# Hand-overs of the first and the last attention pair reworked, with identity turns in TensorE's waits

## The edit

- The first pair's keys and queries are loaded by two engines' queues, and two small coefficient loads that stood ahead of them come later. The three turns of the first pair write to three PSUM buffers instead of one, without a wait for the copies in between; the queries are copied by VectorE instead of ScalarE.
- Of the global rows, all but the last pair's part of the last batch are loaded back from DRAM before the last pair ends. That last part goes from `og_sb` straight into the tile, and is turned, copied and multiplied by itself. The wait for the store moves to those who read the whole of x.
- Thirteen fills of routing tables move from VectorE's start to GpSimd; the three operations on token numbers stay on VectorE and move to the end of the first pair.
- `keep_warm` turns the identity into a PSUM buffer that nobody reads: 14 and 6 times around the first turns, in each digit of the first round, between its later steps, and 97 times after the list is written.
- VectorE starts the second round (`round_begin(dve, 1)` and its first compare) before the first expert's weight and row splits instead of behind them.

The diff, without most of its unchanged lines, the new semaphore, and eleven of the thirteen fills removed from VectorE:

```diff
@@ -275,8 +276,8 @@
-        def load_qk(sp, n, par):
-            for dst, src in ((kn, k_l), (qn, q_l)):
+        def load_qk(sp, n, par, which=((kn, k_l), (qn, q_l))):
+            for dst, src in which:
                 for h in range(2):
@@ -308,9 +309,11 @@
             for n in range(2):
-                load_qk(sp, n, n)
                 if n == 0:
+                    load_qk(sp, 0, 0, ((kn, k_l),))
                     load_global(sp, 0)
+                else:
+                    load_qk(sp, n, n)
                 load_v(sp, n, n)
@@ -318,6 +321,8 @@
                         sp.dma_start(wg2[rows, :, h * E:(h + 1) * E], gates[rows, :, :]).then_inc(s_wgate, 16)
+            sp.dma_start(coef[:, 0:4], ra.partition_broadcast(P)).then_inc(s_coef, 16)
+            sp.dma_start(coef[:, 4:6], rb.partition_broadcast(P)).then_inc(s_coef, 16)
@@ -337,6 +342,11 @@
+                if last == PAIRS - 1:
+                    sp.wait_ge(s_ogst[0], 16 * (PAIRS // 2) + 1)
+                    for b in range(B):
+                        cols = DM if b < B - 1 else DM - P
+                        sp.dma_start(xg[b * SG:(b + 1) * SG, 0:cols], x_dram[b * S:b * S + SG, 0:cols]).then_inc(s_xg, 16)
                 sp.wait_ge(s_o, n + 2)
@@ -345,14 +355,18 @@
             both_parities(sp, body)
+            sp.wait_ge(s_og, PAIRS + 1)
+            for h in range(2):
+                sp.dma_start(xg[(B - 1) * SG:B * SG, DM - P + h * D:DM - P + (h + 1) * D], og_sb[1][h * SG:(h + 1) * SG, :])\
+                    .then_inc(s_xglast, 16)
             send_global(PAIRS - 1, 1)
-            for par in range(2):
-                sp.wait_ge(s_ogst[par], 16 * (PAIRS // 2) + 1)
-            for b in range(B):
-                sp.dma_start(xg[b * SG:(b + 1) * SG, :], x_dram[b * S:b * S + SG, :]).then_inc(s_xg, 16)
+
+        def keep_warm(count, home):
+            for _ in range(count):
+                nc.tensor.transpose(home[:, 0:P], identf[:, :], identf[:, :])
         def attention_pe(pe):
-            def turn(par, kind, loaded, use, given):
+            def turn(par, kind, loaded, use, given, home=pX):
@@ -365,9 +379,9 @@
                     for i in range(NI):
-                        last = nc.tensor.transpose(pX[:, i * P:(i + 1) * P], src[:, i, :], identf[:, :])
+                        last = nc.tensor.transpose(home[:, i * P:(i + 1) * P], src[:, i, :], identf[:, :])
                 else:
-                    last = nc.tensor.transpose(pX[:, 0:P], kqgn[:, 2 * par:2 * par + 2, :], identf[:, :])
+                    last = nc.tensor.transpose(home[:, 0:P], kqgn[:, 2 * par:2 * par + 2, :], identf[:, :])
                 last.then_inc(s_xp, 1)
@@ -413,10 +427,12 @@
             pe.wait_ge(s_ident, 3)
+            keep_warm(14, pS)
             pe.wait_ge(s_mask, 6)
...
             for kind in range(3):
-                turn(0, kind, 1, kind, 1)
+                turn(0, kind, 1, 0, 1, (pX, pO, pT[1])[kind])
+            keep_warm(6, pS)
             pe.wait_ge(s_xe, 3)
@@ -482,12 +498,18 @@
             for c in range(HP):
-                t = nc.tensor.transpose(pX[:, c * P:(c + 1) * P], xg[:, c * P:(c + 1) * P], identf[:, :])
-            t.then_inc(s_gxt, 1)
+                if c == HP - 1:
+                    pe.wait_ge(s_xglast, 32)
+                home = pX[:, c * P:(c + 1) * P] if c < HP - 1 else pT[0][:, 0:P]
+                t = nc.tensor.transpose(home, xg[:, c * P:(c + 1) * P], identf[:, :])
+                if c >= HP - 2:
+                    t.then_inc(s_gxt, 1)
             pe.wait_ge(s_gxe, 1)
...
             for c in range(HP):
+                if c == HP - 1:
+                    pe.wait_ge(s_gxe, 2)
                 t = nc.tensor.matmul(pO[:, 0:E], xT_tile[:, c * P:(c + 1) * P], wg_sb[:, c, :], start=c == 0, stop=c == HP - 1)
@@ -529,7 +551,6 @@
             keys(0, 0)
-            queries(0, 1)
             for i in range(2):
@@ -554,16 +575,18 @@
             act.wait_ge(s_gxt, 1)
-            copy(xT_tile[:, :], pX[:, :]).then_inc(s_gxe, 1)
+            copy(xT_tile[:, 0:DM - P], pX[:, 0:DM - P]).then_inc(s_gxe, 1)
+            act.wait_ge(s_gxt, 2)
+            copy(xT_tile[:, DM - P:DM], pT[0][:, 0:P]).then_inc(s_gxe, 1)
...
-            def globals_(par, use):
+            def globals_(par, use, home=pX):
                 dve.wait_ge(s_xp, use + 1)
-                copy(kT[par][:, :, P:P + SG], pX[:, 0:SG].unsqueeze(1).to_broadcast([P, NI, SG]))
-                nc.vector.tensor_scalar(qgT[par][0:D, 0, :], pX[0:D, SG:2 * SG], SCALE, None, ALU.mult)
-                nc.vector.tensor_scalar(qgT[par][D:P, 1, :], pX[D:P, SG:2 * SG], SCALE, None, ALU.mult).then_inc(s_xe, 1)
+                copy(kT[par][:, :, P:P + SG], home[:, 0:SG].unsqueeze(1).to_broadcast([P, NI, SG]))
+                nc.vector.tensor_scalar(qgT[par][0:D, 0, :], home[0:D, SG:2 * SG], SCALE, None, ALU.mult)
+                nc.vector.tensor_scalar(qgT[par][D:P, 1, :], home[D:P, SG:2 * SG], SCALE, None, ALU.mult).then_inc(s_xe, 1)
@@ -586,7 +609,9 @@
             dve.wait_ge(s_zero, ZEROS)
-            globals_(0, 2)
+            dve.wait_ge(s_xp, 2)
+            nc.vector.tensor_scalar(qT[0][:, :], pO[:, :], SCALE, None, ALU.mult).then_inc(s_xe, 1)
+            globals_(0, 2, pT[1])
             for i in range(2):
@@ -634,6 +659,8 @@
                 nc.vector.tensor_tensor(tiles, lgtile[:, :, :], tiles, ALU.add).then_inc(s_lgsum, 1)
+                if first(n):
+                    routing_setup_dve(dve)
             both_parities(dve, body)
@@ -751,7 +778,7 @@
         HALF = 10
-        CONSTS = 12
+        CONSTS = 25
@@ -775,8 +802,23 @@
-
-        TSETUP = 16
+            pool.wait_ge(s_const, 12)
+            nc.gpsimd.memset(fresh_e[:, :, :], 1.0).then_inc(s_const, 1)
+            nc.gpsimd.memset(fresh_t[:, :, :], 1.0).then_inc(s_const, 1)
+            pool.wait_ge(s_const, 14)
+            nc.gpsimd.memset(fresh_e[:, :, 0:1], 0.0).then_inc(s_const, 1)
+            nc.gpsimd.memset(fresh_t[:, :, 0:1], 0.0).then_inc(s_const, 1)
+            nc.gpsimd.memset(y[:, :], 0.0).then_inc(s_const, 1)
+            nc.gpsimd.memset(won[:, :, :, :], 0.0).then_inc(s_const, 1)
+            nc.gpsimd.memset(owner[:, :, :], 0.0).then_inc(s_const, 1)
+            nc.gpsimd.memset(room[:, :], float(CAP)).then_inc(s_const, 1)
+            nc.gpsimd.memset(closed[:, :], 0.0).then_inc(s_const, 1)
+            nc.gpsimd.memset(done[:, :], 0.0).then_inc(s_const, 1)
+            nc.gpsimd.memset(room8[:, :], float(CAP)).then_inc(s_const, 1)
+            nc.gpsimd.memset(need8[:, :], float(CAP)).then_inc(s_const, 1)
+            nc.gpsimd.memset(whole[:, NSUB:NSUB + 1], 0.0).then_inc(s_const, 1)
+
+        TSETUP = 3
@@ -790,19 +832,6 @@
             link(nc.vector.tensor_copy(ids[:, :, :], idbits[:, :, :]))
-            link(nc.vector.memset(fresh_e[:, :, :], 1.0))
...
-            link(nc.vector.memset(whole[:, NSUB:NSUB + 1], 0.0))
             assert step[0] == TSETUP
@@ -991,6 +1020,7 @@
             dve.wait_ge(s_lo, 2 * NPART * CUTS)
+            dve.wait_ge(s_const, CONSTS)
             round_begin(dve, 0)
@@ -1041,11 +1071,17 @@
             for j in range(ND):
+                keep_warm(28 if j == 0 else 8, pS)
                 count_choices(pe, 0, j)
+                keep_warm(2, pS)
                 any_enough(pe, 0, j)
+            keep_warm(12, pS)
             sum_taken(pe, 0)
+            keep_warm(28, pS)
             members_before(pe, 0)
+            keep_warm(20, pS)
             list_members(pe, 0)
+            keep_warm(97, pS)
@@ -1066,6 +1102,8 @@
             sp.wait_ge(s_xst[1], 16 * (PAIRS // 2) + 1)
+            for par in range(2):
+                sp.wait_ge(s_ogst[par], 16 * (PAIRS // 2) + 1)
             sp.wait_ge(s_kept, 16 * NPART)
@@ -1116,6 +1154,8 @@
             pool.wait_ge(s_xst[1], 16 * (PAIRS // 2) + 1)
+            for par in range(2):
+                pool.wait_ge(s_ogst[par], 16 * (PAIRS // 2) + 1)
             pool.dma_start(wout_hi[:, :, :], rows).then_inc(s_hi, 16)
@@ -1522,6 +1562,8 @@
+            round_begin(dve, 1)
+            compare(dve, 1, 0)
             for n in range(2):
@@ -1532,8 +1574,6 @@
                 split_h(j)
-            round_begin(dve, 1)
-            compare(dve, 1, 0)
             w1_low(dve, 4, 0)
@@ -1718,8 +1758,6 @@
         def _(sp):
-            sp.dma_start(coef[:, 0:4], ra.partition_broadcast(P)).then_inc(s_coef, 16)
-            sp.dma_start(coef[:, 4:6], rb.partition_broadcast(P)).then_inc(s_coef, 16)
             attention_sp(sp)
@@ -1734,6 +1772,7 @@
         def _(act):
+            load_qk(act, 0, 0, ((qn, q_l),))
             act.preload_act_table_set("natural_log_exp_and_others")
@@ -1741,7 +1780,6 @@
             setup_dve(dve)
-            routing_setup_dve(dve)
             attention_dve(dve)
```

More of the change, by code:

```diff
@@ L207, in routed_ffn @@
         s_xg = sem("s_xg")
+        s_xglast = sem("s_xglast")
         s_gxt = sem("s_gxt")
```

## The computation

```python
# 1. attention over 4 x 8 heads: 32 global rows see all keys, 512 local rows see the globals and a window of 32
k_all, v_all = concat([k_g, k_l]), concat([v_g, v_l])
out_g = softmax(scale * q_g @ k_all.T) @ v_all
s_ll = where(abs(i - j) <= 32, scale * q_l @ k_l.T, -1e9)
out_l = softmax(concat([scale * q_l @ k_g.T, s_ll])) @ concat([v_g, v_l])
x = concat([out_g, out_l])                      # 2304 tokens x 512
# 2. each token goes to one of 8 experts, 288 places each, best logit first
for idx in argsort(-(x @ w_gate).flatten()):
    tok, e = idx // 8, idx % 8
    if assigned[tok] < 0 and counts[e] < 288:
        assigned[tok] = e; counts[e] += 1
out[mask_e] = relu(x[mask_e] @ w1[e]) @ w2[e]    # for each expert e
# 3. a dense layer with a rational function of four and two coefficients
h = out @ w_in
g = (a0 + a1*h + a2*h^2 + a3*h^3) / (1 + |b0|*|h| + |b1|*h^2 + 1e-6)
return g @ w_out
```

## The kernel as it stood

| What | before |
|---|---|
| median of 3 runs (lowest, highest) | 960.1 us (959.39, 960.1) |
| the profiled execution's own time, and its span | 960.45 us, 958.4 us |
| TensorE busy, VectorE busy | 855.8 us (89%), 780.2 us (81%) |
| ScalarE busy, GpSimd busy | 496.4 us (52%), 167.2 us (17%) |
| chain that ended last: TensorE, VectorE, issue, DMA | 62%, 20%, 8%, 4% |
| TensorE busy in tenths, slices 8 to 13 of 40 | 9 3 2 5 9 9 |
| clock granted to TensorE in tenths, the same slices | 9 6 5 6 9 9 |

### One profiled run, no edit

One profiled execution on the slowest core, in us unless ns is written; L12 is line 12 of the kernel. 1 busy time (PEld: TensorE's weight loads), 2 busy tenths in 40 slices (PEclk: granted clock), 3 DMA queues, 4 the chain that ended last, 5 costly groups with the idle time before them and its releaser, 6 DMA issues.

```text
span 958.4 us, 22353 instructions
## 1 busy us (share of the span) xinstructions
PE 855.8 (89%) x7748; PEld 789.6 (82%) x7748; DVE 780.2 (81%) x2081; ACT 496.4 (52%) x1092; POOL 167.2 (17%) x186
## 2 busy tenths in 40 slices
PE   5999999932599999999999999999999999999894
PEld 3777777721589989998998899899989988999894
DVE  4777777746589988989898899889898988996683
ACT  3667666600237723862573377238525732772662
POOL 2233334441002020102102010201021020103001
PEclk9999999965699999999999999999999999999998
DMA  5665667669123032003301220320033012203000
GB/s 107 174 152 151 153 185 208 179 225 304 47 83 95 1 112 88 23 0 111 111 0 45 94 83 0 111 88 23 1 110 111 0 57 95 70 0 103 9 1 24
DMA packets 117614, 84.64 MB, mean 88 GB/s; under 512 B 77136, under 2 KB 101712, under 8 KB 117456
## 3 DMA queue, kind: packets, MB, share of 16 engines
q1 hardware_dynamic: 101824, 58.51, 21.4%
q0 software_dynamic: 15760, 25.75, 9.2%
HBM read 71.08 MB, written 13.11 MB: 88 GB/s over the span
## 4 chain that ended last, share of the span: by engine, by line
PE 62%; DVE 20%; issue 8%; DMA 4%; ACT 3%; SPq 1%; POOL 1%; DVEq 1%; ACTq 0%; POOLq 0%
PE pS L1289 11%; PE pS L1291 9%; PE pS L1290 9%; PE pT L1289 3%; PE pT L1290 3%; PE pT L1291 3%; PE pS L376 2%; PE pO L1013 2%; DVE g_lo L1560 2%; PE pX L368 2%; DMA qn<-in_q_l 2%; PE pO L396 2%; PE pS L444 2%; DVE ge L879 2%; DVE num L1581 1%
## 5 line engine op out<-in xcount | busy, mean ns | idle before, releaser
L1289 PE MATMUL pS<-x_hi,win_hi 128*128 128x272 f32 x512 | 150.0, 293 | 3.7 <-DVE x_lo L1555 3.0
L1291 PE MATMUL pS<-x_hi,win_lo 128*128 128x272 f32 x512 | 148.2, 289 | 0.0
L1290 PE MATMUL pS<-x_lo,win_hi 128*128 128x272 f32 x512 | 147.5, 288 | 0.0
L1708 POOL DMA_INDIRECT out<-orow,number x32 | 45.1, 1411 | 382.8 <-DVE orow L1672 333.0
L1289 PEld LDWEIGHTS pS<-x_hi,win_hi 128*128 128x128 f32 x512 | 96.4, 188 | 6.1 <-DVE x_lo L1555 4.5
L1290 PEld LDWEIGHTS pS<-x_lo,win_hi 128*128 128x128 f32 x512 | 96.4, 188 | 0.0
L1291 PEld LDWEIGHTS pS<-x_hi,win_lo 128*128 128x128 f32 x512 | 96.3, 188 | 0.0
L1289 PE MATMUL pT<-g_hi,wout_hi 128*128 128x272 f32 x256 | 75.4, 295 | 16.0 <-DVE g_lo L1560 16.0
L1289 PE MATMUL pS<-x_hi,w_hi 128*128 128x272 f32 x256 | 81.5, 318 | 0.6 <-DVE w_lo L1225 0.6
L1683 POOL DMA_INDIRECT xrow<-x_rows,number_next x32 | 38.2, 1193 | 243.3 <-DVE number_next L986 206.9
L1434 ACT ACTIVATE h_hi<-pS 128x272 fp32r<-128x272 f32 x64 | 25.4, 397 | 104.7 <-PE pS L1291 104.5
(11 more groups left out here) (251 smaller groups left out, 2652.2 us busy)
## 6 DMA issues: line engine op xcount, KB each, us to landing
w_raw<-in_moe_w SPq DMA_DIRECT2D x64, 512.0 KB, 4.7
kn<-in_k_l SPq DMA_DIRECT2D x32, 128.0 KB, 2.5
qn<-in_q_l SPq DMA_DIRECT2D x32, 128.0 KB, 2.9
vn<-in_v_l SPq DMA_DIRECT2D x16, 256.0 KB, 3.9
x_rows<-o_sb SPq DMA_DIRECT2D x16, 256.0 KB, 2.3
stage<-in_moe_w_in POOLq DMA_DIRECT2D x8, 512.0 KB, 5.1
stage<-in_moe_w_out POOLq DMA_DIRECT2D x8, 512.0 KB, 4.9
wout_low<-stage_lo POOLq DMA_DIRECT2D x8, 512.0 KB, 3.1
```

Source lines behind the costliest of these rows:

```text
L1289: nc.tensor.matmul(dst, hi, x_hi, start=start, stop=False)
L1290: nc.tensor.matmul(dst, hi, x_lo, start=False, stop=False)
L1291: return nc.tensor.matmul(dst, lo, x_hi, start=False, stop=stop)
L1708: nc.gpsimd.indirect_dma_start(out, bass.IndirectOffsetOnAxis(number[:, s:s + 1].bitcast(U32), 0), orow[s][:, :], None).then_inc(s_send, 16)
```

## A guess before measuring

The prediction took hand-overs between single steps, where TensorE idles, as what the change shortens, with the experts unchanged: 960.1 - 2.8 - 4.1 - 2.6 - 5.0 = 945.6 us, in 8 of 10 cases between 941.0 and 950.5.

## Measured

Run time went up by 1.4%.

The change made the kernel slower: 974.35 us (median of 4 runs, 973.99 to 974.92) against 960.03 us before (4 runs, 959.39 to 960.1), a ratio of 1.0141 with a 95% interval from 1.0125 to 1.0158. The forecast was 945.6 us.

A forecast was written before the change was run, and what follows sets the result against it.

The forecast's parts named there:

- The experts behind are the same work: Passes behind the first expert: the change shortens only hand-overs where TensorE idles, so these were put at no change.
- What the change shortens: Hand-overs between single steps where TensorE idles: savings there should reach the end, 2.8, 4.1, 2.6 and 5.0 us.
- the first pair: Kernel start: earlier loads from two queues and turns without copies between save 2.8 us, three added token operations included.
- from the last pair's end to the first round: Gate's last part: one 32-row transfer is worth about 6 us, but VectorE's wait for GpSimd's split allows 4.1 us.
- the first round, to the list: Six counts, six sums and the list save about 2.6 us at full clock, if identity turns fit VectorE's steps.
- the first gather: Wait for the first expert's rows: no saving of its own; the second round was to run during it.
- the first expert: Second round run during the gather saves 3.2 us, the clock gives some 2 more: 5 us.
- The limits named for the first pair and for the start of the round: Second pair's loads leave only about 2 us earlier; GpSimd's last split ends at 202.03 us, allowing 4.1 us at most.
- The way to a slower time: Clock stays at half during identity turns: 97 take 26.7 us, outlast the gather's 11 us; some 963 us, slower 0.03.

## Looking back

### Why the prediction was wrong

The main cause: the change moved VectorE's loop over experts to a place in its code from which each branch back waits for code to be transferred. At the head of the third pass VectorE idles 1.62 and then 2.05 us, TensorE waits 2.81 instead of 1.11 us for the comparison there, and the granted clock of TensorE is at 0.50 for the 6.8 us behind it (3.4 or 6.8 us in each pass). A pass, from one expert's read-out to the next, takes 92.26 instead of 87.50 us, and the six passes with a branch back lose 28.5 us. Six instructions that only count, put ahead of the loop of the changed kernel, bring the passes back to 87.52 us and the kernel to 947.4 us, close to the forecast 945.6; the routing tables set by GpSimd, put alone into the kernel before, slow it to 988.8 us.

**"The experts behind are the same work."** This step failed: the prediction put the passes behind the first expert at no change, and they lost 28.5 us. The work is the same to the instruction, but not its place. By the diff 11 instructions fewer stand ahead of the loop: 13 fills moved to GpSimd, one multiplication and one wait added. No row of the profile before could show it, since its passes have no transfers of code for VectorE. The Trainium skill, page "Runtime: NRT & Kernel Launch", section "Instruction fetch mechanics", tells of the wait behind a branch whose target is not held, and the 1.62 us agree with it. The prediction had not asked what stands ahead of the loop.

**What the change shortens, 14.5 us in the sum.** This held: at the read-out of the first expert the changed kernel was ahead by 339.4 - 325.2 = 14.2 us. Term by term:

| Term | forecast | measured |
|---|---|---|
| the first pair | 2.8 us | 2.65 us at the second pair's first turn, 2.3 us at the last pair's end |
| from the last pair's end to the first round | 4.1 us | 4.0 us |
| the first round, to the list | 2.6 us | 1.4 us |
| the first gather | 0 | 0.1 us longer |
| the first expert | 5.0 us | 6.7 us |

**The limits named for the first pair and for the start of the round held.** The first pair was to be capped by the second pair's loads: TensorE waits 2.96 us there, and the loads land only 2.63 us earlier. The round was to be capped by GpSimd's last split, at 206.22 - 202.03 us, which is 4.2 and not the 4.1 written: it starts 0.21 us after that split ends, at 199.77 us. The two gains could add up only because the split itself ended 2.26 us earlier, which the prediction did not say; with the split still at 202.03 us the start of the round could have come 4.2 us earlier in all, where it came 6.2 us earlier.

**The first round was sized too high.** The forecast let six counts, six sums and the list shrink with the clock. The clock rose from 0.50 to 1.00 in it, and yet a wide count still takes 0.97 instead of 1.15 us: its last 7 of 17 matmuls follow the second half of VectorE's comparison, whose two halves take 1.44 us. Without the identity turns the round took 28.66 us, with them 27.74 us; the clock is worth 0.9 us there.

**The first expert was sized too low.** Forecast were 3.2 us from the second round, begun during the gather, and 2 from the clock. Without any identity turn the first expert took 88.1 us against 93.4 before, so most of the 6.7 us came with the earlier second round, and the turns took off another 1.4 us. The second round's place was not tried alone.

**The way to a slower time was another than the one named.** Named was a clock that stays at half during the identity turns, with the 97 turns behind the list at 0.275 us each outlasting the gather. The first 28 turns of the first round did run slow, 5.86 us at 0.21 us each, but most of that while VectorE waited for GpSimd or prepared the first digit: they ended 0.8 us after VectorE began its first comparison at 202.70 us. From 205 us on the clock was 1.00, and the 97 turns ended at 237.81 us, 0.7 us before the first gathered rows were turned. All turns together are worth 977.8 - 974.35 = 3.4 us, from one run without them; 2.6 us of that stand at the read-out of the first expert.

**How far the mechanism is shown.** Counted in the traces, with the instructions of earlier loops taken once, 453 instructions of VectorE stand ahead of the loop in the kernel before and 442 in the changed one. Three more places are on record. With the tables alone moved to GpSimd they are 441, and there are five transfers of 8192 bytes a pass, as in the changed kernel; with six instructions of padding in the changed kernel they are 448, and there are none; with 114, which the trace lists as 113 more, they are 555, and there are five again. So neither fewer nor more instructions are good as such. The second wait came before the loop's third instruction in the changed kernel, and before its fourth where the loop starts one instruction earlier, so a block of code ends at the same place in both. With blocks of 128 instructions (8192 bytes, if one takes 64) the loop lies in three blocks in the two quick kernels and in four in the three slow ones, whether one counts its 286 written instructions or the 292 that the trace lists a pass. Why four blocks are one too many stays open: an engine that holds four, one of them loaded ahead, would give just these five transfers, but that was not measured by itself. That page of the Trainium skill gives blocks of 16 KiB, or 256 instructions, which is 64 bytes for each. The transfers for VectorE here are half that long, and with blocks of 256 the place with 114 instructions of padding would have been quick; so the measurement decides.

### What to carry to other kernels

Instructions taken out ahead of a loop move the loop in its engine's code, and a loop that lay well may come to lie badly: here 11 instructions cost 28.5 us, twice what the change gained up to the loop. After any edit compare the passes of unchanged loops, and look at the page's code queue (13 packets against 44) and for idle time put down to "issue" right behind a branch back. If they have grown, a few empty instructions ahead of the loop can tell whether it is that. One number of them is not enough to rule it out: six took the waits away here, 114 left them.

### What the runs showed of the hardware that was not expected

- A single transfer of 8192 bytes of code took 0.3 to 0.7 us in the passes of the changed kernel, but the register instruction at the loop's head came 3.56 us after the branch in the third pass, against 0.28 us in the kernel before, where no code was transferred.
- An idle stretch of TensorE of 1.1 us a pass left the granted clock at 1.00 in all passes; stretches of 2.4 to 3.0 us at the same place came with a fall to 0.50 in each of them in the changed kernel. The length of the stretch does not settle it alone: with 114 instructions of padding one of 2.51 us left the clock at 1.00.
- Turning the identity held the granted clock at 1.00 through 20 us in which TensorE had little else to do; without the turns it stayed at 0.50 in that stretch.
